# The products of two PSUM sums alternate one by one inside the loop of a fused attention and two-FFN kernel

## The edit

Inside the hardware loop the twelve products of y1 and y2 of a step are issued by one function that takes them in turns: one of y1, one of y2. First come the eight with the upper halves of the activations, then the four with the lower halves. The waits of both sums stand in front of each of these two groups. Outside the loop the order is as before.

```diff
--- before.py
+++ after.py
@@ -619,6 +619,30 @@
                     pe.wait_ge(lin_lo_set, 1)
                     transpose_a(1)
                 b_ = At(I, q, p, LAG_B)
+                looped = not isinstance(I, int)
+
+                def both_sums(b_, d):
+
+                    if d.pair == 0:
+                        pe.wait_ge(stage_set, d.tile())
+                    pe.wait_ge(gate_hi_set, d.pairs(1))
+                    for k in range(2):
+                        b1, b2 = 2 * b_.pair + k, 2 * d.pair + k
+                        for w1, w2 in ((wo1_hi, wo2_hi), (wo1_lo, wo2_lo)):
+                            first = b2 == 0 and w2 is wo2_hi
+                            pe.matmul(y1_ps[:], w1[:, b1], relu_hi[:, b_.ring, k, :], start=False, stop=False,
+                                      skip_group_check=True)
+                            pe.matmul(y2_ps[:], w2[:, b2], gate_hi[:, d.ring, k, :], start=first, stop=False,
+                                      skip_group_check=True)
+                    pe.wait_ge(relu_lo_set, b_.pairs(1))
+                    pe.wait_ge(gate_lo_set, d.pairs(1))
+                    for k in range(2):
+                        b1, b2 = 2 * b_.pair + k, 2 * d.pair + k
+                        mm1 = with_lo(y1_ps[:], wo1_hi[:, b1], relu_lo[:, b_.ring, k, :], b1 == FB - 1)
+                        mm2 = with_lo(y2_ps[:], wo2_hi[:, b2], gate_lo[:, d.ring, k, :], b2 == FB - 1)
+                    mm1.then_inc(y1_mm, 1)
+                    mm2.then_inc(y2_mm, 1)
+
                 if b_.exists():
                     opening = b_.static and b_.number() == 0
                     if b_.pair == 0:
@@ -632,15 +656,18 @@
                     if opening:
                         pe.wait_ge(wo1_lo_set, b_.pair // 2 + 1)
                     pe.wait_ge(relu_hi_set, b_.pairs(1))
-                    for k in range(2):
-                        b = 2 * b_.pair + k
-                        with_hi(y1_bank(b_), wo1_hi[:, b], wo1_lo[:, b],
-                                relu_hi[:, b_.ring, k, 0:b_.width()], opening and b == 0)
-                    pe.wait_ge(relu_lo_set, b_.pairs(1))
-                    for k in range(2):
-                        b = 2 * b_.pair + k
-                        mm = with_lo(y1_bank(b_), wo1_hi[:, b], relu_lo[:, b_.ring, k, 0:b_.width()], b == FB - 1)
-                    mm.then_inc(y1_mm, 1)
+                    if looped:
+                        both_sums(b_, At(I, q, p, LAG_D))
+                    else:
+                        for k in range(2):
+                            b = 2 * b_.pair + k
+                            with_hi(y1_bank(b_), wo1_hi[:, b], wo1_lo[:, b],
+                                    relu_hi[:, b_.ring, k, 0:b_.width()], opening and b == 0)
+                        pe.wait_ge(relu_lo_set, b_.pairs(1))
+                        for k in range(2):
+                            b = 2 * b_.pair + k
+                            mm = with_lo(y1_bank(b_), wo1_hi[:, b], relu_lo[:, b_.ring, k, 0:b_.width()], b == FB - 1)
+                        mm.then_inc(y1_mm, 1)
                 drain = last_steps(I, q, p)
 
                 def y2_hi(d):
@@ -674,7 +701,7 @@
                 if drain == 4:
                     y2_hi(At(I, q, p, LAG_D + 1))
                 d = At(I, q, p, LAG_D + 2 * (drain > 5))
-                if d.exists() and drain not in (3, 4, 5):
+                if d.exists() and not looped and drain not in (3, 4, 5):
                     y2_hi(d)
                     if drain not in (0, 1, 2):
                         y2_lo(d)
```

## The program it belongs to

```python
N, C, m = 12480, 128, 32           # tokens, width, inducing points;  d_ff = 2048
def mab(q, kv):                    # softmax attention, scale 1/sqrt(C)
    ...
h = mab(I, x)                      # (32, 128)
x1 = mab(x, h)                     # (12480, 128)
g1 = relu-like(x1 @ w_in)          # np.maximum(h, 0) + alpha * np.minimum(h, 0)
y1 = g1 @ w_out
u  = y1 @ w_in2                    # (12480, 2048)
y2 = (u * np.cos(u)) @ w_out2      # float32 in and out
```

## The kernel as it stood

| what | value |
|---|---|
| median of 3 runs (lowest to highest) | 953.49 us (952.3 to 953.75) |
| the profiled execution's own time | 953.45 us |
| its span in the profile | 951.7 us |
| TensorE (PE) busy | 940.7 us, 99% of the span, 4541 products |
| VectorE (DVE) busy | 780.3 us, 82% |
| ScalarE (ACT) busy | 792.2 us, 83% |
| GpSimd (POOL) busy | 521.5 us, 55% |
| mean of one GpSimd subtraction for `gate_lo` (128x1024) | 2354 ns |
| granted TensorE clock in that execution | 0.999 of full |
| TensorE's share of the chain of waits that ended last | 95% |

### Profiler output for the unedited kernel

How to read it: one execution, slowest core, us unless ns; L and a number is a source line. 1 busy time by engine, 2 the same in 40 slices (tenths; PEclk the granted TensorE clock), 3 DMA queues, 4 the chain that set the end, 5 groups by cost and what they waited for, 6 DMA issues and landing times.

```text
span 951.7 us, 14156 instructions
## 1 busy us (share of the span) xinstructions
PE 940.7 (99%) x4541; PEld 770.5 (81%) x4541; DVE 780.3 (82%) x782; ACT 792.2 (83%) x887; POOL 521.5 (55%) x274
## 2 busy tenths in 40 slices
PE   9899999999999999999999999999999999999997
PEld 6568888888888888888888888888888888888886
DVE  4888888888888888888788888888888888888786
ACT  4588888888888888888888888888888888888896
POOL 0566565555565565555555555555555556555565
PEclk9999999999999999999999999999999999999999
DMA  9310101101001001001001001001000000000000
GB/s 338 100 47 9 23 3 21 23 1 23 17 6 22 11 11 22 11 11 22 11 11 22 11 11 22 10 12 22 8 14 19 9 16 14 13 18 5 12 12 17
DMA packets 74444, 24.04 MB, mean 25 GB/s; under 512 B 58272, under 2 KB 69680, under 8 KB 74160
## 3 DMA queue, kind: packets, MB, share of 16 engines
q1 hardware_dynamic: 73920, 23.61, 9.8%
q10 hardware_dynamic: 496, 0.07, 0.0%
HBM read 10.61 MB, written 6.39 MB: 18 GB/s over the span
## 4 chain that ended last, share of the span: by engine, by line
PE 95%; DVE 2%; ACT 1%; issue 1%; SPq 0%; DMA 0%; POOL 0%; DVEq 0%; ACTq 0%
PE y_ps L418 18%; PE y_ps L423 18%; PE y_ps L419 18%; PE u_ps L418 9%; PE t_ps L609 9%; PE u_ps L419 9%; PE u_ps L423 9%; PE t_ps L437 1%; PE y_ps L630 1%; PE u_ps L449 1%; PE u_ps L437 1%; SPq L376 0%; PE y_ps L427 0%; DMA hw<-hw_halves 0%; PE u_ps L540 0%
## 5 line engine op out<-in xcount | busy, mean ns | idle before, releaser
L1155 POOL TENSOR_TENSOR gate_lo<-gate,gate_hi 128x1024 fp32r<-128x1024 f32 (+1 forms) x199 | 468.5, 2354 | 383.7 <-ACT gate_hi L796 383.7
L1041 DVE SCALAR_TENSOR_TENSOR gate<-u_ps,angle 128x1024 f32<-128x1024 f32 (+1 forms) x196 | 237.4, 1211 | 82.9 <-ACT angle L770 82.8
L776 ACT ACTIVATE turns<-u_ps 128x1024 int32<-128x1024 f32 (+1 forms) x197 | 200.0, 1015 | 123.4 <-PE u_ps L423 122.2
L999 DVE SCALAR_TENSOR_TENSOR angle<-turns,u_ps 128x1024 f32<-128x1024 int32 (+1 forms) x197 | 236.4, 1200 | 62.9 <-ACT turns L776 60.0
L1016 DVE SCALAR_TENSOR_TENSOR relu_lo<-t_ps,relu_hi 128x1024 fp32r<-128x1024 f32 (+1 forms) x195 | 232.0, 1190 | 0.9 <-ACT relu_hi L782 0.9
L796 ACT ACTIVATE gate_hi<-gate 128x1024 fp32r<-128x1024 f32 (+1 forms) x199 | 207.0, 1040 | 1.4 <-DVE gate L1041 1.3
L770 ACT ACTIVATE angle<-angle 128x1024 f32<-128x1024 f32 (+1 forms) x200 | 207.6, 1038 | 0.6 <-DVE angle L999 0.4
L782 ACT ACTIVATE relu_hi<-t_ps 128x1024 fp32r<-128x1024 f32 (+1 forms) x195 | 195.1, 1000 | 3.4 <-PE t_ps L609 3.4
L418 PE MATMUL y_ps<-relu_hi,wo_hi 128*128 128x512 f32 (+1 forms) x402 | 154.8, 386 | 0.0
L419 PE MATMUL y_ps<-relu_hi,wo_lo 128*128 128x512 f32 (+1 forms) x402 | 154.2, 385 | 0.0
L418 PE MATMUL y_ps<-gate_hi,wo_hi 128*128 128x512 f32 (+1 forms) x398 | 153.5, 386 | 0.3 <-ACT gate_hi L796 0.3
(11 more groups left out here) (152 smaller groups left out, 760.9 us busy)
## 6 DMA issues: line engine op xcount, KB each, us to landing
out<-out_stage SPq DMA_DIRECT2D x96, 64.0 KB, 2.2
a_t<-a_turned SPq DMA_DIRECT2D x352, 16.0 KB, 1.8
x_nat<-in_x SPq DMA_DIRECT2D x9, 512.0 KB, 8.6
wi<-in_moe_w_in SPq DMA_DIRECT2D x2, 1024.0 KB, 15.3
x_nat<-in_x SPq DMA_DIRECT2D x6, 256.0 KB, 3.7
hw<-hw_halves SPq DMA_DIRECT2D x12, 64.0 KB, 2.0
a_t<-a_turned SPq DMA_DIRECT2D x12, 8.0 KB, 1.8
x_nat<-in_x SPq DMA_DIRECT2D x1, 96.0 KB, 10.8
```

Of the source, the lines that this page charges most:

```text
L776: act.activation(turns[:, c.ring, :, 0:c.width()], u_banks(c), ACT.Identity, bias=0.25).then_inc(turns_set, 1)
L999: dve.scalar_tensor_tensor(out=angle[:, c.ring, :, 0:wide], in0=turns[:, c.ring, :, 0:wide], scalar=0.25, in1=u_banks(c), op0=ALU.subtract ...
L1041: dve.scalar_tensor_tensor(out=gate_of(e), in0=u_banks(e), scalar=TWO_PI, in1=angle[:, e.ring, :, 0:e.width()], op0=ALU.mult, op1=ALU.mult ...
L1155: pool.tensor_tensor(lo[:, 0:n], gate_of(g)[:, 0:n], hi[:, 0:n], ALU.subtract).then_inc(gate_lo_set, 1)
```

## On the chip

Slower: a run takes 3.0% more time than it did.

The changed kernel takes 981.51 us (median of 5 runs, 980.98 to 982.42), against 953.49 us for the kernel before, run beside it: a ratio of 1.0303, with a 95% interval from 1.0292 to 1.0315. It is 28.0 us slower. The profiled execution took 981.98 us.

The account below looks back on a forecast made before the run. The prediction took TensorE, busy for 99% of the span, to bound the loop; 953.5 us plus 17 for the transpose stop and 1.5 for half the gate_lo term gave 972 us, range 968 to 976.

Parts of the forecast that it names:

- The pace of a product: Looped y1 and y2 products: changing the bank with every product brings nothing; a product stays at about 0.2265 us.
- The stop for the transpose: Step 4: TensorE waits from 513.32 until VectorE's transpose of y2's bank ends at 514.25; about 0.95 us a tile, 17 us.
- The sum: The forecast time: 953.5 + 17 + 1.5, or 972 us, with half of the small gate_lo term taken.
- The stop for gate_lo: Wait for GpSimd's gate_lo, late because y1's last product moves in step 0: 0.1 to 0.2 us a tile, 2 to 3 us.
- The chain itself: y1 read at about 534.1 instead of 533.11, gate_hi ends near 535.7, gate_lo near 538.1; its wait stands at about 538.0.
- The way to the other side: Looped alternating products each lose 11 ns in one bank; 19 us back, 953 us. Chances: 0.03 faster, 0.04 within 0.2%.

## Looking back

### Why the direction and the mechanism were right and the size was not

**The main cause, as measured.** Alternating the products forced both sums' waits in front of the first product of the group. In step 4 of a tile, y1's products, which never needed y2's bank, now wait with it for VectorE's transpose of that bank. Moving that one wait in the kernel before, with no product moved, made it 20.5 us slower (973.06 against 952.52 us); with step 4 alone in the old order the loss was 8.2 us (960.77 against 952.52 us) instead of 28.0 (981.51 against 953.49). The rest, about 8 us, is a second stop once per tile, in step 1, for GpSimd's gate_lo, which is late because y1's sum ends five products later in step 0, and is asked for two products earlier: with steps 0 and 4 in the old order nothing was left (952.54 against 952.52 us).

**The pace of a product: right.** The prediction said that a product takes the same time whether its bank changes or not, since the hidden layer's pair already changed banks at 0.225 us a product. With steps 0 and 4 in the old order and the 1296 y products of the other six steps alternating, the kernel took 1.0 times the time of before (0.9991 to 1.001). That bounds gain or cost of a change of bank at 952.5 x 0.001 / 1296, under 1 ns a product. The Trainium skill, page "Perfetto Trace Analysis", section "Matmuls", advises that independent groups of products rotate through the banks of PSUM so that the emptying of one overlaps with the products of the next. These two sums already had banks of their own, and the old order had six y1 products, 1.36 us, running while the transpose emptied y2's bank; alternating one by one took that overlap away. The trace agrees as far as the overlap goes: it was worth 20.5 us, while the change of bank with each product measured zero by itself.

**The stop for the transpose: right in place, too small in size.** The sum had 0.95 us a tile, 17 us: from the product's due time to the end of the transpose (its own rows give 514.25 - 513.32 = 0.93, and 0.92 to 0.94 was measured). The wait moved alone cost 1.14 us a tile, 20.5 us. The missing term is what a stop costs beyond the end of the work that it waits for, the releaser: TensorE started 0.05 to 0.11 us after the transpose ended (528.96 to 529.06 in one tile), the product behind came 0.07 to 0.11 us later than the pace, and some ten more were a little slow, at about 0.23 us instead of 0.2265. The Trainium skill, page "PSUM — Partial Sum Buffer", section "PSUM bank collisions raise a hardware error", says that the hardware doesn't hold one engine back when two touch a bank at once, so the hand-over has to be guarded by a semaphore; no run here tried it without. By that rule the wait can't be dropped, only its place chosen.

**The stop for gate_lo, and the price of both stops: the step that failed.** The prediction gave the stop for gate_lo 0.1 to 0.2 us a tile, 2 to 3 us, and took half of that into the sum, 1.5 us. It measured 0.45 us a tile, about 8 us. These 6.5 us and the 3.5 us of the stop in step 4 make 10.0 us, and the kernel came out 9.5 us above the 972 that the sum had given. The chain itself was forecast well: gate_lo was to end near 538.1 in the time of the kernel before, 3.9 us after its step began at 534.18, and ended 4.01 us after it (515.99 against 511.98). In the loop it ended 0.14 to 0.25 us after the product that waits for it was due, 0.19 on average, where the forecast was 0.1 to 0.2. What failed is the price. First, both stops were priced up to the releaser's end and no further. In step 1 TensorE started 0.14 to 0.15 us after gate_lo's end (515.99 to 516.13), the product behind came another 0.08 us late and the next ones were a little slow, 0.26 us in all; with the 0.21 us of the stop in step 4 (1.14 - 0.93) that is 0.47 us a tile, about 8.5 us in 18 tiles and most of what the sum missed. Second, a term that the sum's own rows gave as 2 to 3 us was halved, as if it were a matter of chance: 1.5 us stood for 18 x 0.19 = 3.4. Part of that 0.19 is the duration of gate_lo, which came from the page's mean, 2.354 us, with the shorter forms of the rest of the kernel in it, where the loop's form takes 2.41.

**What the 8 us come from.** It takes two things together: y1's late end, which makes gate_lo end 1.05 us later, and the alternation in step 1, which asks for it two products, 0.45 us, earlier; before, there were 1.35 us to spare. With steps 1 and 4 in the old order the stop goes although y1 still ends late, and 1.8 us remain (954.32 against 952.52 us); their place in the trace is step 2, where relu_lo ends 1 us later too and the pair of products that waits for it takes 0.54 us instead of 0.45, but no run tested that wait alone. With steps 0 and 4 in the old order y1 ends early, gate_lo is there 0.97 us before it is asked for in the alternating step 1, and nothing remains. The late end of y1's sum is thus part of both, of the stop in step 1 and of what remains without it.

**The way to the other side: refuted.** That accumulating into one bank holds products back, with 11 ns to be had from each, would have put the two kernels without the stops (steps 0 and 4, or 1 and 4, in the old order) 14 us below 952.5 us. They were at 952.5 and 954.3.

### What to carry to other kernels

When two chains of work are interleaved on a saturated in-order engine, each inherits the other's waits, and the one that used to go first ends later; look for the rare waits, once per tile, before the common ones, and compare the new place of each in the engine's order with its releaser's end. Here it was enough to keep the old order in two of eight steps: the one in which a sum opens on a bank that another engine is just emptying, and the one in which the sum that would end later has a reader waiting. Price a stop as the distance from the due time to the releaser's end plus what it takes to get going again (here 0.2 to 0.3 us, more than the wait itself at the smaller of the two stops), times the number of tiles, with the duration of the form in the loop and not the page's mean.

### What the hardware showed that was not expected

- After a stop, TensorE began 0.05 to 0.15 us behind the releaser's end, the next product came after 0.30 to 0.34 us instead of 0.2265, and some ten further products went at about 0.231 us (529.37 to 531.68) before the pace was back. Together a stop of 0.93 us by its releaser cost 1.14 us, and one of 0.19 us cost 0.45.
- The granted clock didn't react: stops of 0.3 to 0.4 and 1.0 us every 38 us left it at 2.4 GHz (0.999, where it was 0.999 before).
- With one wait for several semaphores the profile's attribution of a stop alternated between the transpose and "issue" from tile to tile, while the distance between starts was nearly the same (0.98 and 1.03 us). A wait moved by itself was attributed 18 times out of 18.
